# Output products of a gated feed-forward stage in three parts, placed between the block products

### Which function is being tuned?

```python
def _moe2_ref(x, w_a, w_b, w_out):      # x 2304 x 512, w_a and w_b 512 x 1536, w_out 1536 x 512
    a = x @ w_a
    b = x @ w_b
    return (a * b @ w_out).astype(np.float32)

def reference(**kwargs):
    ...
    attn_out = _attn_ref(**attn_kwargs)
    x = np.ascontiguousarray(attn_out.transpose(0, 2, 1, 3)).reshape(B * S, H * D)
    x = _moe_ref(x=x, **moe_kwargs)
    return _moe2_ref(x=x, **moe2_kwargs)
```

### What does the change do?

The output products of a step are no longer done in one piece behind its seven block products. They are done in three parts of two token groups each: groups 0 and 1 behind the second block product of the next step, groups 2 and 3 behind its fourth, groups 4 and 5 behind its seventh. The wait for `ab_lo` stands ahead of the first part. The last step's output products still come in one piece at the end. The six evictions of a finished tile, three at the end of its following step and three in the step after that, become three pairs within the following step: one ahead of the low parts of the next chunk, one behind them, one at the end of the step. The first output products of a new tile wait for their own banks' evictions rather than for all six.

```diff
--- before.py
+++ after.py
@@ -1142,15 +1142,16 @@
                                      tile_lo[b][:, x, k, :], k == 0, k == 1)
                     last.then_inc(s_p, 1)
 
-                def down(q):
+                def down(q, groups):
                     n, f = q // FC, q % FC
-                    pe.wait_ge(s_gl, q + 1)
-                    if q == 0:
+                    if groups[0] == 0:
+                        pe.wait_ge(s_gl, q + 1)
+                    if q == 0 and groups[0] == 0:
                         pe.wait_ge(s_gate, 9)
                     elif f == 0:
-                        pe.wait_ge(s_os, MS * n)
+                        at_least(pe, s_os, MS * (n - 1) + groups[-1] + 1 if n else 0)
                     wh, wl = wo_hi[q % 3], wo_lo[q % 3]
-                    for s in range(MS):
+                    for s in groups:
                         cols = slice(s * P, (s + 1) * P)
                         nc.tensor.matmul(o_ps[s][:, :], gh[q % 2][:, cols], wh[:, :], start=(f == 0), stop=False)
                         nc.tensor.matmul(o_ps[s][:, :], gh[q % 2][:, cols], wl[:, :], start=False, stop=False)
@@ -1158,7 +1159,7 @@
                                                 stop=(f == FC - 1))
                         if f == FC - 1:
                             last.then_inc(s_o, 1)
-                    if f < FC - 1:
+                    if f < FC - 1 and groups[-1] == MS - 1:
                         last.then_inc(s_down, 1)
 
                 transposes(0, (0, 1, 2, 3))
@@ -1171,9 +1172,9 @@
                 for q in range(STEPS):
                     for j in range(SUMS):
                         product(q, j)
-                    if q:
-                        down(q - 1)
-                down(STEPS - 1)
+                        if q and j in (1, 3, 6):
+                            down(q - 1, {1: (0, 1), 3: (2, 3), 6: (4, 5)}[j])
+                down(STEPS - 1, range(MS))
 
             @block.scalar
             def _(act):
@@ -1328,12 +1329,15 @@
                     nc.vector.tensor_tensor(a_sb[:, 0:HT], odd_ps, p1[:, :], ALU.add).then_inc(s_add, 1)
                     dve.wait_ge(s_p, SUMS * q + 3)
                     nc.vector.tensor_tensor(u2[:, :], even_ps, p1[:, :], ALU.add).then_inc(s_add, 1)
-                    if f == 1 and n:
-                        for s in range(3, MS):
+                    if f == 0 and n:
+                        for s in range(2):
                             scaled(n - 1, s)
                     if q + 1 < STEPS:
                         for k in range(3):
                             chunk_lo(q + 1, k)
+                    if f == 0 and n:
+                        for s in range(2, 4):
+                            scaled(n - 1, s)
                     dve.wait_ge(s_p, SUMS * q + 5)
                     dve.wait_ge(s_add, 5 * q + 2)
                     nc.vector.tensor_tensor(u3[:, :], even_ps, u2[:, :], ALU.add).then_inc(s_add, 1)
@@ -1355,7 +1359,7 @@
                     if unit:
                         tile_lo_unit(*unit)
                     if f == 0 and n:
-                        for s in range(3):
+                        for s in range(4, MS):
                             scaled(n - 1, s)
 
                 steps = [0]
```

### What did one profiled run look like?

One profiled execution on the slowest core, in us unless ns is written; L12 is line 12 of the kernel. 1 busy time (PEld: TensorE's weight loads), 2 busy tenths in 40 slices (PEclk: granted clock), 3 DMA queues, 4 the chain that ended last, 5 costly groups with the idle time before them and its releaser, 6 DMA issues.

```text
span 1056.7 us, 19383 instructions
## 1 busy us (share of the span) xinstructions
PE 965.1 (91%) x6596; PEld 844.0 (80%) x6597; DVE 684.5 (65%) x1242; ACT 508.3 (48%) x888; POOL 514.3 (49%) x376
## 2 busy tenths in 40 slices
PE   4899999999973998999998999999989989999995
PEld 3676666666642998999988889988979989889994
DVE  6888888888843233332344665878767877766663
ACT  5877777777750244444544433433324433324330
POOL 4444444544332705554437745656465655554432
PEclk9999999999995998999998999999999999999998
DMA  4131322232512424445555133221141211221201
GB/s 169 57 114 56 133 78 93 96 130 82 190 47 107 130 106 137 172 162 202 206 203 190 60 117 120 66 85 60 60 180 60 88 61 62 92 89 60 90 1 60
DMA packets 39281, 112.79 MB, mean 107 GB/s; under 512 B 9711, under 2 KB 23812, under 8 KB 35260
## 3 DMA queue, kind: packets, MB, share of 16 engines
q1 hardware_dynamic: 26172, 77.48, 21.1%
q0 software_dynamic: 7872, 28.53, 7.7%
q10 hardware_dynamic: 5184, 6.10, 1.7%
HBM read 97.36 MB, written 14.72 MB: 106 GB/s over the span
## 4 chain that ended last, share of the span: by engine, by line
PE 53%; DVE 4%; POOL 4%; issue 3%; DMA 2%; ACT 1%; ACTq 1%; SPq 0%; POOLq 0%; DVEq 0%
PE bank L1022 13%; PE bank L1024 13%; PE bank L1023 13%; PE bank L1155 5%; PE bank L1156 5%; PE bank L1157 5%; POOL weights_lo L1448 2%; PE bank L1091 1%; DMA weights_raw<-in_w 1%; DMA rows<-token_rows,ordered_token 1%; DVE out_weights_lo L1296 1%; DVE chunk_lo L1296 1%; DVE out_sb L1321 1%; POOL tile_sums L1522 1%; DMA next_window_tokens<-ordered_tokens 1%
## 5 line engine op out<-in xcount | busy, mean ns | idle before, releaser
L1022 PE MATMUL bank<-tile_hi,chunk_hi 128*128 128x384 f32 x504 | 171.5, 340 | 13.1 <-DVE sum L1339 12.3
L1024 PE MATMUL bank<-tile_hi,chunk_lo 128*128 128x384 f32 x504 | 170.2, 338 | 0.0
L1023 PE MATMUL bank<-tile_lo,chunk_hi 128*128 128x384 f32 x504 | 170.0, 337 | 0.0
L279 POOL TENSOR_TENSOR qk_lo<-raw_qk,qk_hi 128x704 fp32r<-128x704 f32 (+2 forms) x45 | 74.8, 1664 | 139.1 <-ACT qk_hi L511 139.1
L1301 DVE SCALAR_TENSOR_TENSOR h_lo<-bank,h_hi 128x270 fp32r<-128x270 f32 (+1 forms) x72 | 31.8, 453 | 148.5 <-ACT h_hi L1213 148.5
L490 ACT ACTIVATE exp<-scores,negmax_tau 128x576 f32<-128x576 f32 x144 | 103.3, 745 | 47.7 <-DVE negmax_tau L586 46.8
L586 DVE TENSOR_REDUCE negmax_tau<-scores 128x1 f32<-128x576 f32 x144 | 105.1, 755 | 21.7 <-PE scores L340 20.7
L1022 PEld LDWEIGHTS bank<-tile_hi,chunk_hi 128*128 128x128 f32 x504 | 94.8, 188 | 18.5 <-DVE sum L1339 15.2
L1533 POOL TENSOR_TENSOR chunk_sums<-chunk_raw 128x512 f32<-128x512 f32 x36 | 63.8, 1771 | 91.0 <-DVE chunk_lo L1296 79.0
L606 DVE SCALAR_TENSOR_TENSOR probs<-scores,thresh,exp 128x576 f32<-128x576 f32 x128 | 100.1, 815 | 7.2 <-DVE thresh L593 3.1
L1242 ACT COPY product<-bank 128x384 f32<-128x384 f32 x72 | 34.6, 481 | 143.5 <-PE bank L1024 143.5
(11 more groups left out here) (200 smaller groups left out, 2542.2 us busy)
## 6 DMA issues: line engine op xcount, KB each, us to landing
chunk_raw<-in_w SPq DMA_DIRECT2D x36, 768.0 KB, 4.3
weights_raw<-in_w SPq DMA_DIRECT2D x8, 2048.0 KB, 8.2
weights_raw<-in_w POOLq DMA_DIRECT2D x8, 2048.0 KB, 7.8
raw_qk<-in_qk SPq DMA_DIRECT2D x15, 1040.0 KB, 5.0
values<-in_vg SPq DMA_DIRECT2D x16, 392.0 KB, 3.1
tile_y<-ordered_yT SPq DMA_DIRECT2D x3, 1536.0 KB, 7.7
token_rows<-work SPq DMA_DIRECT2D x16, 256.0 KB, 2.5
ordered_yT<-y ACTq DMA_DIRECT2D x7, 540.0 KB, 3.8
```

The lines of the kernel that those rows point to most:

```text
L279: nc.gpsimd.tensor_tensor(lo[b][:, c0:c1], raw[b][:, c0:c1], hi[b][:, c0:c1].bitcast(F32), ALU.subtract).then_inc(s_split, 1)
L1022: nc.tensor.matmul(out, wh, ah, start=first, stop=False)
L1023: nc.tensor.matmul(out, wh, al, start=False, stop=False)
L1024: return nc.tensor.matmul(out, wl, ah, start=False, stop=last)
```

### What were the times without the change?

| what | value |
|---|---|
| time, median of 3 runs (lowest to highest) | 1055.95 us (1055.49 to 1058.48) |
| the profiled execution's own time | 1058.38 us |
| its span in the profile | 1056.7 us |
| TensorE busy with multiplications | 965.1 us (91%) |
| VectorE busy | 684.5 us (65%) |
| ScalarE busy | 508.3 us (48%) |
| GpSimd busy | 514.3 us (49%) |
| share of TensorE in the chain that ended last | 53% |
| share of VectorE in it | 4% |

### What was predicted before the run?

TensorE was taken to bound the last stage; 15 us of new low-part waits plus 2 at the end minus 9 saved gave +8 us, and as some waits may shrink, 1062 us was forecast, between 1052 and 1070 (slower 0.72).

### What happened to the run time?

Run time went up by 0.98%.

| | before | after |
|---|---|---|
| median (lowest to highest) | 1056.34 us (1055.49 to 1058.48, 4 runs) | 1068.19 us (1066.24 to 1069.48, 4 runs) |
| ratio, 95% interval | | 1.0098, 1.0071 to 1.0125 |
| span of the profiled execution | 1056.7 us | 1066.3 us |
| first block product to last output product of the last stage | 613.50 to 1043.90, 430.4 us | 612.47 to 1054.91, 442.4 us |

By the medians the kernel became 11.9 us slower, by the ratio 10.4 us (7.5 to 13.2). In the two profiled executions, 9.6 us apart, the last stage is 12.0 us longer, what lies ahead of it 1.0 us shorter, and what lies behind its last multiplication 1.4 us shorter. The work in the stage is the same 2160 multiplications.

What follows compares the result with a forecast made beforehand.

Steps and rivals of the forecast that it cites:

- The wait for the low part in each step: Ahead of each chunk's first output products: TensorE stands still 3.75 + 0.2 - 3.5 = 0.45 us in 34 chunks, 15 us.
- The last step's output products wait for their input: At the very end: the last chunk's output products have only 1.4 us of cover, about 2 us more.
- Most of the wait for the third sum goes: Before the seventh block product: VectorE gets about 1.4 us more, so 11.8 - 2.8 = 9 us is saved.
- The wait that was left at the two tile ends: At two chunks after a tile's end: four evictions stand ahead of the third sum, leaving about 1.4 us of wait each.
- The sum, +8 us: Last stage: 15 + 2 - 9 = +8 us; since some new waits may shrink, 1062 us was forecast.
- the allowance of 2 us: Taken off the +8 us sum because some of the new waits may shrink, giving the forecast of 1062 us.
- The other side, 1049 us: Low part arrives within 3.5 us, no new wait arises: 1055.95 - 9 + 2 = 1049 us; faster was given 0.17.

### Why was the prediction right in its direction and short in its size?

The main cause of the slowdown: the product's low part isn't ready when the first part of the output products is due. VectorE needs four operations for it (the last sum, the product, the low part of the next chunk, the low part of the product), 3.75 us, and after the change only a third of the previous output products and two block products, 3.5 us, run in that time. TensorE loses 19.5 us over the 35 first parts. Moved behind one more block product, with all else as in the change, the first part waits no more and the kernel takes 1053.37 instead of 1068.19 us; moved one block product ahead, it takes 1102.98 us.

1. *The wait for the low part in each step, 0.45 us in 34 steps, 15 us in all*: the mechanism was right, the sum too small. There are 35 such places, and the changed kernel lost 19.5 us in them. In 28 of them the loss is 0.40 to 0.47 us, as worked out. In the other seven it is 0.83 to 1.11 us. In four of these the product a*b takes VectorE 1.56 to 1.60 us instead of 0.96, while GpSimd forms a sum of the next token tile. The timeline of the changed kernel at one of them:

```profile
814.81 1.84 POOL L1526 TENSOR_TENSOR tile_sums<-tile_y 128x768 f32<-128x768 f32 x1
...
815.31 0.56 DVE L1349 TENSOR_TENSOR a_sb<-bank,sum 128x384 f32<-128x384 f32 x1 [0.50 <-PE bank L1024]
815.90 1.56 DVE L1352 TENSOR_TENSOR ab<-a_sb,b_sb 128x768 f32<-128x768 f32 x1
...
818.53 0.94 DVE L1356 TENSOR_TENSOR ab_lo<-ab,ab_hi 128x768 fp32r<-128x768 f32 x1
...
819.52 0.50 PE L1156 MATMUL bank<-out_weights_hi,ab_hi 128*128 128x512 f32 x1 [0.77 <-DVE ab_lo L1356]
```

   GpSimd's operation ends at 816.65, VectorE's 0.81 us later. The Trainium skill, "SBUF — State Buffer", section "Who interferes with whom", says that a VectorE instruction with two inputs in SBUF contends with a GpSimd instruction that reads SBUF, and that the order of issue decides which of the two waits; the trace agrees, 1.56 us where 0.96 us is the rule, with GpSimd's operation issued 1.09 us earlier. No run moved GpSimd's operation, so this cause of the longer product is read from the trace and not tested. In the remaining three places VectorE's last sum itself came late: at the start of the same step TensorE had already lost 0.6 to 0.9 us waiting for it. In the kernel before these four products a*b took 1.74 to 1.82 us and cost nothing, since 42 more multiplications stood between them and the output products. The prediction took one quiet step as the pattern of all.

2. *The last step's output products wait for their input, about 2 us*: right. They waited 2.3 us; the forecast's own terms, 3.75 + 0.2 - 1.4, would have given 2.5. What the forecast didn't have is TensorE's clock. Behind the wait its granted clock stood at 0.50, which is its lower level of 1.2 GHz, and eight multiplications of 512 columns followed each other after 0.42 instead of 0.23 us, 1.6 us more in the last stage. In the kernel's time only 0.3 us of that show, since the kernel ends with GpSimd's stores of the last tile, 1.28 us apart, which began before the slow multiplications were over: from the first of the last step's output products to the end it took 17.0 us, against 16.7 us in the kernel before. With the previous output products put back in one piece in the last step alone, the granted clock was 1.00 throughout the last stage and the median 1064.23 us, 4.0 us less; by the traces the wait, these 0.3 us and the wait ahead of that step's first part (0.5 us) make 3.1 us. The Trainium skill, "TensorE: Matmul & The Clock Gate", section "What's actually happening", says that the array's clock is gated by how busy the engine has been of late; the trace agrees, with 1.00 ahead of the idle 2.3 us and 0.50 behind them. The length of the wait doesn't settle it alone: with the first part of the output products one block product earlier in each step, the same wait of 2.3 us left the clock at 1.00. The kernel before had the half clock behind its two longest waits for the third sum, of 2.4 and 2.5 us.

3. *Most of the wait for the third sum goes, 9 us saved*: right, and a little more. All losses other than the two above fell from 14.9 to 3.5 us, 11.4 us; the shrinking of the longest waits also gave back the half clock behind them, which had cost about 3.1 us in the kernel before. The wait that was left at the two tile ends, 1.4 us each by the forecast, measured 1.7 us.

4. *The sum, +8 us, set down to +6 because some of the new waits might shrink*: by the traces it is 19.5 + 2.6 - 11.4 = 10.7 us; measured were 11.9 us between the medians, or 10.4 us by the ratio (7.5 to 13.2 us). The size missed in two steps. The waits of the first term were sized 15 us and measured 19.5 us, 2.4 us of which the larger saving took back. And the allowance of 2 us had no ground: nothing in the rows spoke for shorter waits, and what varied from step to step made them longer.

5. *The other side, 1049 us, if VectorE's four steps came in time*: they didn't. With one more block product of cover, which makes the same condition true, the kernel took 1053.37 us. The wait at the end, 2.3 us, was in that sum already. It stays above 1049 us because with the first part there 7.5 us are lost where output products give way to block products, mostly waiting for a step's first sum on VectorE: the other losses fell by 6.6 us, from 14.9 to 8.3, and not by 9.

That cutting the output products in three costs something by itself is ruled out as the cause: with the same number of cuts the kernel came out 0.2% faster than the one before (ratio 0.9979, 0.9962 to 0.9996). The new order of the evictions has no measurable share: with the old order the kernel took 1069.23 us, and the wait of 1.7 us at each of the two tile ends only moved from the third sum to the first part of the output products.

### What carries over to other kernels?

Work that is run one step late covers the latency of its own input as well as that of others: before it is moved forward to fill one gap, add up the chain that makes its input and the work that will still stand between them, here 3.75 us against 3.5 us. A loss of 0.4 us in every step of a loop outweighs a few long waits, and one block product's length of slack (1.06 us) decided between 1053 and 1068 us. Take the chain's slowest step from the trace, not a typical one, since an operation that is off the path today can be longer at no cost.

### What did the runs show of the hardware that had not been expected?

- A wait of TensorE cost more than the time by which the input was late: at 892.03 the low part came 0.26 us after the multiplication's place in the stream, the multiplication started 0.31 us behind that place, and the one after it another 0.11 us late.
- In the changed kernel and the one before, waits of 2.3 to 2.5 us in the last stage were followed by a granted clock of 0.50; waits of up to 1.8 us, and 35 of about half a microsecond, 12 us apart, left it at 1.00. The length of one wait doesn't decide it: with the first part one block product earlier, one of two waits of 2.0 us was followed by slow multiplications (mean granted clock 0.58 from 674.0 to 676.5 us) and one of 2.3 us was not (1.00 from 1084.5 to 1089 us).
- A slower TensorE at the very end cost little: eight output products at half clock lengthened the last stage by 1.6 us and the kernel by 0.3 us, because the stores behind them, 1.28 us apart, set the end.
